# Local softmax exponentials: ten ScalarE operations from PSUM with a bias, in place of VectorE subtractions and one ScalarE operation

**Profiler page.** One profiled execution on the slowest core, in us unless ns is written; L12 is line 12 of the kernel. 1 busy time (PEld: TensorE's weight loads), 2 busy tenths in 40 slices (PEclk: granted clock), 3 DMA queues, 4 the chain that ended last, 5 costly groups with the idle time before them and its releaser, 6 DMA issues.

```text
span 750.1 us, 12199 instructions
## 1 busy us (share of the span) xinstructions
PE 732.8 (98%) x4966; PEld 639.6 (85%) x4969; DVE 304.4 (41%) x540; ACT 233.9 (31%) x547; POOL 172.8 (23%) x222
## 2 busy tenths in 40 slices
PE   8899989899999999999999999999999999999998
PEld 4688768788888888888888888888888888888887
DVE  6799896311122112211131112211276574829291
ACT  3566565201021012101111111111164553627271
POOL 5887666894000000000000002434200000000000
PEclk9999899999999999999999999999999999999999
DMA  9566432442000000000000001111000101010101
GB/s 287 186 207 200 167 137 77 122 134 83 0 1 1 1 0 1 1 0 1 1 1 0 1 1 29 56 57 29 0 1 13 40 0 51 1 50 2 51 1 50
DMA packets 16230, 38.28 MB, mean 51 GB/s; under 512 B 1968, under 2 KB 4528, under 8 KB 16176
## 3 DMA queue, kind: packets, MB, share of 16 engines
q1 hardware_dynamic: 16176, 37.51, 15.3%
HBM read 32.78 MB, written 4.72 MB: 50 GB/s over the span
## 4 chain that ended last, share of the span: by engine, by line
PE 92%; DMA 2%; POOL 2%; DVE 1%; ACT 1%; issue 1%; ACTq 0%; POOLq 0%
PE ps L438 27%; PE ps L440 27%; PE ps L439 27%; DMA qk<-qk_t 2%; PE ps L511 2%; PE ps L546 2%; PE ps L533 1%; PE ps L521 1%; PE ps L474 1%; PE ps L454 1%; PE ps L484 1%; PE ps L467 1%; ACT pd L712 1%; PE ps L561 1%; PE ps L598 1%
## 5 line engine op out<-in xcount | busy, mean ns | idle before, releaser
L940 DVE SCALAR_TENSOR_TENSOR h_lo<-ps,h_hi 128x462 fp32r<-128x462 f32 (+1 forms) x80 | 51.1, 639 | 322.3 <-ACT h_hi L761 322.3
L761 ACT ACTIVATE h_hi<-ps 128x462 fp32r<-128x462 f32 (+1 forms) x80 | 44.5, 557 | 342.7 <-PE ps L440 342.7
L438 PE MATMUL ps<-h_hi,wb 128*128 128x462 f32 (+1 forms) x320 | 119.2, 373 | 0.6 <-POOL wb L388 0.6
L438 PE MATMUL ps<-x_hi,wa_a 128*128 128x462 f32 (+1 forms) x320 | 119.4, 373 | 0.0
L439 PE MATMUL ps<-x_lo,wa_a 128*128 128x462 f32 (+1 forms) x320 | 119.3, 373 | 0.0
L440 PE MATMUL ps<-h_hi,wb 128*128 128x462 f32 (+1 forms) x320 | 119.2, 373 | 0.0
L440 PE MATMUL ps<-x_hi,wa_a 128*128 128x462 f32 (+1 forms) x320 | 119.2, 372 | 0.0
L439 PE MATMUL ps<-h_lo,wb 128*128 128x462 f32 (+1 forms) x320 | 118.6, 371 | 0.0
L386 POOL CAST wa_a<-stage 128x512 fp32r<-128x512 f32 x16 | 9.8, 612 | 301.1 <-PE ps L440 301.1
L438 PEld LDWEIGHTS ps<-h_hi,wb 128*128 128x128 f32 x320 | 60.3, 188 | 7.4 <-POOL wb L388 0.8
L438 PEld LDWEIGHTS ps<-x_hi,wa_a 128*128 128x128 f32 x320 | 60.4, 189 | 7.1
(11 more groups left out here) (97 smaller groups left out, 1064.8 us busy)
## 6 DMA issues: line engine op xcount, KB each, us to landing
stage<-w_slots SPq DMA_DIRECT2D x48, 256.0 KB, 2.6
qk<-qk_t SPq DMA_DIRECT2D x16, 586.0 KB, 5.8
vw<-v_win SPq DMA_DIRECT2D x16, 320.0 KB, 2.8
vg<-v_grp SPq DMA_DIRECT2D x16, 288.0 KB
out_t<-ostage SPq DMA_DIRECT2D x12, 231.0 KB, 2.0
out_t<-ostage SPq DMA_DIRECT2D x4, 230.5 KB, 2.1
out_t<-ostage SPq DMA_DIRECT2D x4, 230.0 KB, 2.0
um<-u_mix SPq DMA_DIRECT2D x1, 320.0 KB, 12.6
```

Source lines behind the costliest of these rows:

```text
L438: t.matmul(dst, w_lo, a_hi, start=start, stop=False)
L761: a.activation(h_hi[:, m % 4, 0:TILES[tile]], h_ps(m, TILES[tile]), ACT.Relu).then_inc(hhi_ready, 1)
L940: v.scalar_tensor_tensor(h_lo[:, m % 4, 0:w], h_ps(m, w), 0.0, h_hi[:, m % 4, 0:w].bitcast(F32), ALU.max, ALU.subtract).then_inc(hlo_ready, 1)
```

**Starting point.**

- time, median of 3 runs: 751.68 us (751.3 to 755.51)
- profiled execution, own time: 751.92 us
- its span: 750.1 us
- busy PE, DVE, ACT, POOL: 732.8, 304.4, 233.9, 172.8 us
- granted TensorE clock, mean: 0.995
- maxima of the local scores (L864): first at 7.5 us, last at 116.3 us

**Task.**

```python
# q, k, v: (4, 8, 576, 64); scale = 1/8
mask = np.abs(pos[:, None] - pos[None, :]) < 4
scores = np.where(mask, scale * q @ k.T, -1e9)
scores = scores - np.max(scores, axis=-1, keepdims=True)
attn = np.exp(scores)
attn = attn / (np.sum(attn, axis=-1, keepdims=True) + 1e-09)
x = attn @ v + repeat(softmax(pooled q, k) @ pooled v, 4)
u = x + mix(x, U, V)
y = u + np.maximum(u @ w_ch1, 0) @ w_ch2
h = np.maximum(y @ w_in, 0)          # then a convolution of 3 taps
out = (h * sigmoid(conv(h))) @ w_out
```

**Patch.** VectorE multiplies the row maxima by minus the scale into a new tile `biasl`. ScalarE then reads each of the ten blocks of 64 columns from PSUM, and computes exp(scale x + bias) into `pl`. TensorE's wait before it overwrites `sl` is now on the exponentials (`lexp_ready`); the wait for a free `pl` moves from VectorE to ScalarE.

```diff
@@ tensor: local_scores(n)
                 if n >= 1:
-                    pe.wait_ge(lsub_ready, n)
+                    pe.wait_ge(lexp_ready, n)
@@ tensor: loop
                 if n == NP:
-                    pe.wait_ge(lsub_ready, NP)
+                    pe.wait_ge(lexp_ready, NP)
@@ scalar
             def local_exponentials(n):
-                act.wait_ge(lsub_ready, n + 1)
-                a.activation(pl[:, n % RING, :], pl[:, n % RING, :], ACT.Exp, scale=SCALE).then_inc(lexp_ready, 1)
+                act.wait_ge(lbias_ready, n + 1)
+                if n >= RING:
+                    act.wait_ge(pt_ready, n - RING + 1)
+                for i in range(NI):
+                    for h in range(2):
+                        last = a.activation(pl_blocks(n)[:, i, half_of(h, i), :], sl[:, h, i, :], ACT.Exp,
+                                            bias=biasl[:, n % 2, h, i:i + 1], scale=SCALE)
+                last.then_inc(lexp_ready, 1)
@@ vector: local_maxima(n)
                 v.tensor_reduce(nmaxl[:, n % 2, :, :], sl, AX_X, ALU.max).then_inc(lmax_ready, 1)
                 dve.wait_ge(lmax_ready, n + 1)
-                if n >= RING:
-                    dve.wait_ge(pt_ready, n - RING + 1)
-                v.tensor_tensor(pl_blocks(n)[:, 0:NI:2, :, :].rearrange("p i h k -> p h i k"), sl[:, :, 0:NI:2, :],
-                                nmaxl[:, n % 2, :, 0:NI:2].unsqueeze(3).to_broadcast([128, 2, NI - NI // 2, KW]),
-                                ALU.subtract)
-                v.tensor_tensor(pl_blocks(n)[:, 1:NI:2, ::-1, :].rearrange("p i h k -> p h i k"), sl[:, :, 1:NI:2, :],
-                                nmaxl[:, n % 2, :, 1:NI:2].unsqueeze(3).to_broadcast([128, 2, NI // 2, KW]),
-                                ALU.subtract).then_inc(lsub_ready, 1)
+                v.tensor_scalar(biasl[:, n % 2, :, :], nmaxl[:, n % 2, :, :], -SCALE, None,
+                                ALU.mult).then_inc(lbias_ready, 1)
```

More of the change, by code:

```diff
@@ L115, in build @@
         nmaxl = sb("nmaxl", [128, 2, 2, NI], stack=att)
+        biasl = sb("biasl", [128, 2, 2, NI], stack=att)
         sums = sb("sums", [128, 2, NW + 4, 2], stack=att)
@@ L119, in build @@
         biasd = sb("biasd", [GH, 2, 4], stack=att)
-        sb("att_rest", [128, 2544], stack=att)
+        sb("att_rest", [128, 2524], stack=att)
         xq = sb("xq", [128, 2, TB, 128], stack=att)
@@ L157, in build @@
         lmax_ready = sem("lmax_ready")
-        lsub_ready = sem("lsub_ready")
+        lbias_ready = sem("lbias_ready")
         lexp_ready = sem("lexp_ready")
```

**Predicted.** TensorE was taken as full in the middle attention pairs. Seven pairs at +0.3 us, four at +0.5 us and four at -0.4 us were summed to about +2.5 us, with 753.5 us forecast, range 749 to 758 us.

**Effect.** The kernel now needs 1.1% more time.

The changed kernel takes 761.65 us (median of 7 runs, 759.2 to 764.68), beside 753.99 us for the kernel before on the same chip (median of 7 runs, 751.3 to 755.51): a ratio of 1.0109, 95% interval 1.0082 to 1.0137. It is slower, by about 8 us, and above the range of the prediction.

What follows compares the result with a forecast made beforehand.

Steps and rivals of the forecast that it cites:

- VectorE's saved subtractions: Middle attention pairs: two subtractions hold VectorE 0.8 us a pair; the saved 0.7 us cannot shorten pairs where TensorE is full.
- the ten operations: ScalarE in each attention pair: ten exponentials over 64 columns, 0.2 us each, about 2.0 us, 1.3 us more than before.
- four pairs at -0.7 us: Strongest way to faster: exponentials overlap at 0.12 us each, waits absorb all, four MLP-rounding pairs gain 0.7 us; 748.5 us.
- the slack: ScalarE behind the old exponential: waits of 0.64 us (pooled product) and 0.34 us (tokens) absorb most of the added 1.3 us.
- seven pairs at +0.3 us: Attention pairs where the remaining 0.3 us of exponential time goes into ScalarE's loop of copies, which also feeds the transposes.
- TensorE's new wait: Attention stage: TensorE waiting for the exponentials instead of the subtractions falls near where it arrives anyway; no term in the sum.
- The first pairs: First few attention pairs, where VectorE already waits for the exponential: about 0.5 us lost each, four pairs in the sum.
- The pairs that round the MLP's input: Four attention pairs where TensorE waits for VectorE's additions, which come sooner: about 0.4 us gained each.
- the small multiplication: VectorE's multiplication by the scale in each attention pair: takes back perhaps 0.1 us of the 0.8 us saved.

**Why the prediction was wrong.**

**The cause.** Ten exponentials of 64 columns take 2.12 us in a row where one of 640 columns took 0.74 us, and they stand in a closed loop with TensorE: the next scores and, over VectorE's sums and store, the mixing matmul wait for them, and they wait in ScalarE's order for a copy of what TensorE transposes after those scores. The loop takes 7.61 us a pair, where TensorE alone needs 6.93. With one exponential of 0.79 us in the changed kernel (one bias for all blocks, and no change of places of the heads), a pair took 6.92 us again and the kernel 750.0 us; with only the ten exponentials put into the kernel before, a pair took 7.98 us and the kernel 770.85 us; with only TensorE's wait moved to the exponential, 6.93 us and 753.09 us, against 754.48 us for the kernel before beside them.

**What held.** The prediction said that TensorE was full in the middle pairs, so that VectorE's saved subtractions would bring nothing there, and that the ten operations would take about 2.0 us, 1.3 us more. Both came true: they took 2.12 us, ScalarE has 1.26 us more a pair, and with the subtractions gone but a single exponential the pairs stayed at 6.92 us. It also leaned to slower, by 2.5 us. Added to the 751.68 us that it started from, that is 754.2 us and not the 753.5 us forecast, and four pairs at -0.7 us give 748.9 and not 748.5 us; neither decides the outcome. The median of all runs of the kernel before was 2.3 us higher than 751.68, but from either the 7.7 us lost lead beyond the 758 us of the range.

**What failed: the slack.** The prediction let 0.98 us of ScalarE's waits behind the exponential absorb most of the added 1.3 us, and kept 0.3 us a pair. Measured were +0.68 us. The waits read off were ScalarE's own, for the pooled product and the tokens. They say when ScalarE can go on, not when those who read the exponentials need them. The kernel before had, over one turn, the exponential (L697), the next scores (L448), the store (L911), the mixing matmul (L546), and the copy ahead of the next exponential (L731):

```profile
55.46 0.74 ACT L697 ACTIVATE pl<-pl 128x640 f32<-128x640 f32 x1
...
57.33 0.43 PE L448 MATMUL ps<-mask,idb 128*128 128x320 bf16 x2
...
57.80 0.26 DVE L911 TENSOR_TENSOR xt<-ps,odt 128x112 f32<-128x112 f32 x1
...
58.98 1.48 PE L546 MATMUL ps<-xq,um 128*128 128x128 f32 x10
...
62.09 0.40 ACT L731 COPY pdt<-ps 72x288 f32<-72x288 f32 x1 [0.46 <-PE ps L474]
```

The exponential ended at 56.20 us, and TensorE came to the next scores at 57.33, 1.13 us later. VectorE's sums began at once, at 56.23, and the store behind them ended at 58.06, 0.92 us ahead of the mixing at 58.98. So the readers had about 1 us, and that this is near the 0.98 us is chance; 1.38 us were put into it. Around the loop, the time from the exponentials' start to the next scores went from 1.87 to 2.27 us (+0.40), and TensorE's part from those scores to the copy ahead of the next exponentials from 4.76 to 5.05 us (+0.29); from the copy's start to the exponentials it stayed at 0.3 us. Of TensorE's 0.29 us, 0.21 lie ahead of the mixing, which now came 1.86 us after the scores (65.73 to 67.59), with the store ahead of it ending only at 67.46 us. After the change ScalarE is still not full: it has 15.97 of 20 us, and still waits 0.46 us for the transposes just ahead of the last copy before the exponentials. So it is not a full engine that sets the pace but the loop. For the middle the prediction had seven pairs at +0.3 us, about +2; the six steps from pair 5 to 11 were +4.1 us.

**TensorE's new wait.** The prediction said that it falls near where TensorE arrives anyway, and put it at nothing. That is so for a short exponential, where TensorE comes 1.1 us later. With 2.12 us TensorE waits for them, 0.19 us a pair. It is one of several ways by which their length comes through: with the ten in the kernel before, where TensorE still waits for the subtractions, a pair took 7.98 us over sums and store. With the sums moved behind the store of the changed kernel, TensorE no longer waited for the exponentials ahead of the scores, and a pair still took 7.50 us: ScalarE's pooled product behind the ten, and VectorE's work behind that, came late for the second part of the mixing. What TensorE's wait costs alone, with the ten exponentials, was not measured.

**The first pairs.** Predicted was about 0.5 us each for four, 2 us in all; the first three steps, at full clock in both traces, were +0.70, +1.15 and +1.70 us. There the pipeline is not full, and TensorE stands idle for the exponentials. Two rows from the timeline of the changed kernel (L449 is the mask matmul ahead of the scores; in brackets TensorE's idle time and its releaser):

```profile
11.42 0.43 PE L449 MATMUL ps<-mask,idb 128*128 128x320 bf16 x2 [1.60 <-ACT pl L703]
...
17.54 0.43 PE L449 MATMUL ps<-mask,idb 128*128 128x320 bf16 x2 [1.10 <-ACT pl L703]
```

**The pairs that round the MLP's input.** Predicted was -0.4 us for each of four, since TensorE waits there for VectorE's additions. The first of the four was +0.69 us (9.35 against 8.66), the second had low clock in both traces, and the other two gave 8.08 and 8.31 us against 8.45, so -0.4 and -0.1 us. With a single exponential in the changed kernel the last three took 7.94 or 7.95 us, which is -0.5 us, and the first gained nothing. So there is such a gain, in three of the four, and the ten exponentials take part of it back. VectorE's operation for the low part of the rounded input took 1.38 and 1.40 us in those last two steps, and 1.04 us with the single exponential; why was not tested. The saving was smaller than the prediction had it: it took 0.1 us for the small multiplication, which had 0.50 us by the median.

**The clock.** The profiled execution also had 12 us at a mean granted clock of 0.72, after a microsecond (28 to 29 us) in which TensorE stood idle. It lies in the steps from pair 3 to 5, which were 3.2 us longer. What made the clock fall is not shown: at 20 to 28 us TensorE was busy for 5.98 of 8 us, and in the kernel before, which kept the full clock there, for 5.25. Low stretches come and go from run to run in both kernels (mean clock 0.991 to 0.998 in the changed kernel, 0.990 to 0.999 in the one before), so they widen the spread; at an equal mean clock the changed kernel was still 7 to 9 us behind.

**The price of an operation.** The ten exponentials were 325 ns each by the median, and began (2.12 - 0.325)/9 = 0.20 us apart. One of 640 columns, also from PSUM with a bias, took 792 ns, so 576 columns more cost only 0.47 us. The Trainium skill, on the page "ScalarE: Activation LUTs" under "What ACT_TABLE_LOAD costs", puts an activation with a pointer as bias at about 280 ns + 0.833 ns a column, which is an estimate of 333 ns for 64 columns, and lets neighbours overlap by about 93 ns. The trace agrees on the 325 ns; the overlap was larger than that from PSUM (0.13 us), and as stated in place in SBUF (334 ns each, (2.49 - 0.334)/9 = 0.24 us apart).

**What to carry to other kernels.**

Before work is moved to an engine that has idle time, follow what leaves that operation and comes back to it: the slack is what its readers have, not what its engine waits for further down its own queue. A fixed cost that is paid ten times in place of once matters most where the operation stands between two engines that hand work to each other. Freeing one of its readers may bring little, as here 0.1 us a pair, when another stands close behind. Where another engine is already full, taking work off a third one buys nothing there; look for the pairs or stages where it is the one waited for, and price the change from these.

**What was not expected of the hardware.**

VectorE's small multiplication of the row maxima, 128x10 elements from SBUF to SBUF, took 0.17 us twice, and 0.39 to 1.15 us in the other 14 pairs. In each of these 14 it ends within 0.05 us of the end of a GpSimd operation that had begun before it. One of them (timeline, start and length in us):

```profile
37.18 1.25 POOL L362 TENSOR_TENSOR pl<-pl,rec 128x640 f32<-128x640 f32 x1
...
37.32 1.15 DVE L874 TENSOR_SCALAR biasl<-nmaxl 128x10 f32<-128x10 f32 x1
```

GpSimd's operation ends at 38.43 us and VectorE's at 38.47; in another pair they end at 62.43 and 62.45. At 104.29 us, when GpSimd had been done since 104.10, the same multiplication took 0.17 us. VectorE's maximum from PSUM took 0.80 to 0.82 us beside the same operation of GpSimd. The Trainium skill, on the page "SBUF — State Buffer" under "Who interferes with whom", says that such a scalar operation can take a pair of ports that VectorE shares with GpSimd, and that the one that comes second is blocked to the end of the other; the ends in these rows agree. In the middle pairs it did not delay the exponentials, which waited for the copy until 63.46 us anyway.
